# Weight pieces of the last feed-forward by VectorE and ScalarE alone, more unread matmuls, last sums signalled by group

### What does this kernel compute?

```python
x = delta_rule_attention(q, k, v, beta)       # 4 batches, 8 heads, 768 steps, head dim 48 -> x[3072, 384]
...
# routed experts: each token whose skip score is above 0 goes to one of 8
h = np.maximum(xc[mask] @ w1[e], 0.0)         # 384 -> 1024
y[mask] = gate_w[mask, None] * (h @ w2[e])    # 1024 -> 384
out[do_compute] = xc + y
...
# last feed-forward, all 3072 tokens
h = np.maximum(x @ w_in, 0.0)                 # 384 -> 2048
return (h * h @ w_out).astype(np.float32)     # 2048 -> 384
```

### Which lines change?

The GpSimd sums (`whole`) are gone. ScalarE makes the high 16-bit part of the first layer's weights from the 32-bit high part. VectorE then computes what is left of the 32-bit high part (`rest_part`) and adds the 32-bit low part to it (`low_in`), two operations where there was one; for the second layer's weights it is one, as before (`low_out`). VectorE's extra work of a block is split: some of it (`between`) stands between the square and the low part of the hidden block, some (`behind`) behind them. The unread matmuls grow from 38 to 54 behind the routing and from 8 to 15 ahead of the first expert's transposes, and 7 new ones stand behind these transposes. In the last tile each of the four groups of 128 tokens signals its sum, and is drained and stored on its own, by ScalarE and VectorE in turn. The places of the 16-bit weights in memory change with it, TensorE waits for the second layer's pieces one by one, and one transpose of the first tile moves from block 12 to block 13.

```diff
@@ -70,7 +70,8 @@
     return out


-TURNS_ROUTED, TURNS_GATHERED, TURNS_BETWEEN = 38, 8, 52
+TURNS_ROUTED, TURNS_GATHERED, TURNS_BETWEEN = 54, 15, 52
+TURNS_ROWS = 7
 R_ONES = 0
 R_ID = R_ONES + P
 R_THR = R_ID + P
@@ -91,7 +92,7 @@
 HIDDEN = 2.0 ** -62
 UNSCALE = 2.0 ** 31
 EXPONENTS = float(268 << 23)
-TURNED = [(11, 12, 14)] + [(7, 9, 11)] * (NC - 1)
+TURNED = [(11, 13, 14)] + [(7, 9, 11)] * (NC - 1)
 IN, OUT = 0, 1


@@ -1049,16 +1050,20 @@
...
-        w_in_hi_at, w_in_lo_at = places
+        w_in_hi_at, w_in_lo_at, raw_at = places
         half_bytes = 4 * HALF
-        homes = [(over("w_in16_a", F16, w_in_lo_at), over("w_out16_a", F16, w_in_hi_at)),
-                 (over("w_in16_b", F16, w_in_hi_at + half_bytes), over("w_out16_b", F16, w_in_lo_at + half_bytes))]
-        plain = [(over("w_in_whole", F32, w_in_hi_at), raw[:, 0]), (raw[:, 0], raw[:, 1])]
+        first_hi = sb("w_in16_hi_a", [P, HALF], F16)
+        homes = [[(first_hi[:], over("w_in16_lo_a", HALF, F16, w_in_lo_at)),
+                  (over("w_out16_hi_a", HALF, F16, w_in_hi_at), over("w_out16_lo_a", HALF, F16, w_in_hi_at + half_bytes // 2))],
+                 [(over("w_in16_hi_b", HALF, F16, w_in_lo_at + half_bytes // 2), over("w_in16_lo_b", HALF, F16, raw_at + 4096)),
+                  (over("w_out16_hi_b", HALF, F16, w_in_hi_at + half_bytes),
+                   over("w_out16_lo_b", HALF, F16, w_in_hi_at + half_bytes + half_bytes // 2))]]
+        rest = [over("w_in_rest_a", HALF, F32, w_in_hi_at), raw[:, 0]]

         hb = [ctx.enter_context(nc.psum_tensor(f"h{n}", [P, 512], F32)) for n in range(2)]
         acc = [ctx.enter_context(nc.psum_tensor(f"acc{n}", [P, 512], F32)) for n in range(4)]
@@ -1081,16 +1086,20 @@
...
         def w16(part, which, half):

-            return homes[half][which][:, part * HALF:(part + 1) * HALF]
+            return homes[half][which][part]
+
+        def w32(w, which, half, cols):
+            return w[which][:, half, cols].bitcast(F32)

         def nth(which, half, chunk):

@@ -1174,9 +1183,15 @@
                 for a in (0, 2, 1, 3):
                     sp.wait_ge(m_drained[a // 2], 2 * t + a % 2 + 1)
                     sp.dma_start(out[t][:, a], rows_out[:, a]).then_inc(stored, 16)
-            with sp.Fori(0, NC // 2) as j:
+            with sp.Fori(0, NC // 2 - 1) as j:
                 tile(2 * j, 0)
                 tile(2 * j + 1, 1)
+            tile(NC - 2, 0)
+            sp.wait_ge(m_t_full, 3 * NC)
+            load_rows(1, 1)
+            for a in range(4):
+                sp.wait_ge(last_drained[a % 2], a // 2 + 1)
+                sp.dma_start(out[NC - 1][:, a], rows_out[:, a]).then_inc(stored, 16)
             sp.wait_ge(stored, 64 * NC)
             for par in range(2):
                 sp.wait_ge(x2_in[par], 16 * (NC // 2 + 1))
@@ -1253,21 +1268,7 @@
                                    row_scale[:, t % 2].unsqueeze(2).broadcast_to([P, 4, DM]), ALU.mult)\
                     .then_inc(rows_scaled, 1)

-            def whole(half, chunk):
-
-                pool.tensor_tensor(plain[half][IN][:, third(chunk)], w_hi[0][:, half, third(chunk)].bitcast(F32),
-                                   w_lo[0][:, half, third(chunk)].bitcast(F32), ALU.add).then_inc(w_summed, 1)
-
-            pool.wait_ge(both_ready, 1)
-            pool.wait_ge(m_h_full, 8)
-            for c in range(3):
-                whole(0, c)
-            scale_rows(1)
-
-            pool.wait_ge(w16_lo_ready, 6)
-            for c in range(3):
-                whole(1, c)
-            for t in range(2, NC):
+            for t in range(1, NC):
                 scale_rows(t)


@@ -1334,15 +1335,14 @@

             def high_part(which, half, chunk):

-                if which == IN:
-                    act.wait_ge(w_summed, 3 * (half + 1))
-                elif half == 0:
-                    act.wait_ge(w16_lo_ready, 3)
-                act.activation(w16(0, which, half)[:, third(chunk)], plain[half][which][:, third(chunk)], ACT.Copy,
+                if which == OUT:
+                    act.wait_ge(w16_lo_ready, 3 if half == 0 else 9)
+                w = raw[:, half, third(chunk)] if which == OUT else w32(w_hi, IN, half, third(chunk))
+                act.activation(w16(0, which, half)[:, third(chunk)], w, ACT.Copy,
                                scale=w_scale[:, which:which + 1]).then_inc(w16_hi_ready, 1)

-            HIGH = {9: ((IN, 0, 0), (IN, 0, 1)), 10: ((IN, 0, 2),), 12: ((OUT, 0, 0), (OUT, 0, 1)), 13: ((OUT, 0, 2),),
-                    18: ((IN, 1, 0), (IN, 1, 1)), 19: ((IN, 1, 2),), 20: ((OUT, 1, 0), (OUT, 1, 1)), 21: ((OUT, 1, 2),)}
+            HIGH = {9: ((IN, 0, 0), (IN, 0, 1)), 10: ((IN, 0, 2),), 13: ((OUT, 0, 0), (OUT, 0, 1)), 14: ((OUT, 0, 2),),
+                    16: ((IN, 1, 0),), 18: ((IN, 1, 1),), 19: ((IN, 1, 2),), 23: ((OUT, 1, 0), (OUT, 1, 1)), 24: ((OUT, 1, 2),)}

             def drain(t):
                 act.wait_ge(m_acc_full, t + 1)
@@ -1370,7 +1370,11 @@
                         act.wait_ge(scales_ready, 1)
                     for part in HIGH.get(n, ()):
                         high_part(*part)
-            drain(NC - 1)
+            act.wait_ge(stored, 64 * (NC - 1))
+            for a in (0, 2):
+                act.wait_ge(last_acc_full, a + 1)
+                act.activation(rows_out[:, a], acc[a][:, 0:DM], ACT.Copy, scale=out_scale[:, (NC - 1) % 2, a:a + 1])\
+                    .then_inc(last_drained[0], 1)

         @block.vector
         def _(dve):
@@ -1508,11 +1512,27 @@
                                                scalar=w_back[:, OUT:OUT + 1], in1=row_back[:, par],
                                                op0=ALU.mult, op1=ALU.mult))

-            def low_part(which, half, chunk):
-
-                dve.wait_ge(w16_hi_ready, nth(which, half, chunk))
-                dve.scalar_tensor_tensor(out=w16(1, which, half)[:, third(chunk)], in0=plain[half][which][:, third(chunk)],
-                                         scalar=w_scale[:, which:which + 1], in1=w16(0, which, half)[:, third(chunk)],
+            def rest_part(half, chunk):
+
+                dve.wait_ge(w16_hi_ready, nth(IN, half, chunk))
+                dve.scalar_tensor_tensor(out=rest[half][:, third(0 if half else chunk)], in0=w32(w_hi, IN, half, third(chunk)),
+                                         scalar=w_scale[:, IN:IN + 1], in1=w16(0, IN, half)[:, third(chunk)],
+                                         op0=ALU.mult, op1=ALU.subtract).then_inc(w16_rest, 1)
+
+            def low_in(half, chunk):
+
+                dve.wait_ge(w16_rest, 3 * half + chunk + 1)
+                dve.scalar_tensor_tensor(out=w16(1, IN, half)[:, third(chunk)], in0=w32(w_lo, IN, half, third(chunk)),
+                                         scalar=w_scale[:, IN:IN + 1], in1=rest[half][:, third(0 if half else chunk)],
+                                         op0=ALU.mult, op1=ALU.add).then_inc(w16_lo_ready, 1)
+                if half == 1:
+                    dve.wait_ge(w16_lo_ready, nth(IN, half, chunk))
+
+            def low_out(half, chunk):
+
+                dve.wait_ge(w16_hi_ready, nth(OUT, half, chunk))
+                dve.scalar_tensor_tensor(out=w16(1, OUT, half)[:, third(chunk)], in0=raw[:, half, third(chunk)],
+                                         scalar=w_scale[:, OUT:OUT + 1], in1=w16(0, OUT, half)[:, third(chunk)],
                                          op0=ALU.mult, op1=ALU.subtract).then_inc(w16_lo_ready, 1)

             def drain(t):
@@ -1525,14 +1545,32 @@
                         ins = dve.tensor_copy(rows_out[:, a], acc[a][:, 0:DM])
                     ins.then_inc(m_drained[1], 1)

-            SEARCH = {0: (0,), 1: (1,), 2: (2, 3), 3: (4, 5), 4: (6, 7), 5: (8, 9), 6: (10, 11)}
-            LOW = {10: ((IN, 0, 0), (IN, 0, 1)), 11: ((IN, 0, 2),), 13: ((OUT, 0, 0),), 14: ((OUT, 0, 1),), 15: ((OUT, 0, 2),),
-                   19: ((IN, 1, 0),), 20: ((IN, 1, 1),), 21: ((IN, 1, 2),),
-                   22: ((OUT, 1, 0),), 23: ((OUT, 1, 1),), 24: ((OUT, 1, 2),)}
-
-            def weights16(n):
-                for piece in SEARCH.get(n, ()):
-                    w_search(piece)
+            def between(n):
+
+                if n < 7:
+                    w_search(max(n, 2 * n - 2))
+                if n == 8:
+                    dve.wait_ge(units_spread, 1)
+                    chain(dve.tensor_copy(w_unit[:], tb[0][:, 0:2]))
+                    chain(dve.tensor_scalar(w_back[:], w_unit[:], 2.0 ** -14, None, ALU.mult))
+                    dve.tensor_scalar(w_scale[:].bitcast(I32), w_unit[:].bitcast(I32), -1.0, EXPONENTS,
+                                      ALU.mult, ALU.add).then_inc(scales_ready, 1)
+                    dve.wait_ge(scales_ready, 1)
+                if n in (10, 11, 12):
+                    rest_part(0, n - 10)
+                if n in (14, 15):
+                    low_out(0, n - 14)
+                if n in (19, 20, 22):
```

(71 more changed lines are left out.)

### What did one profiled run look like?

The page is one execution under the profiler, slowest core; times in us unless marked ns, Lnnn a source line. Parts: engine busy times, 40 slices in busy tenths (PEclk is TensorE's granted clock), DMA queues, the critical chain, the costliest instruction groups (busy, mean ns, idle before and its releaser), DMA issues.

```text
span 947.9 us, 27501 instructions
## 1 busy us (share of the span) xinstructions
PE 911.5 (96%) x11717; PEld 700.0 (74%) x11718; DVE 550.5 (58%) x1063; ACT 457.4 (48%) x815; POOL 344.9 (36%) x316
## 2 busy tenths in 40 slices
PE   8999999999999998899999997999999999999998
PEld 4889888898888884899999786965555555555554
DVE  5666767668676663365465676766354454444332
ACT  5666666666666662345545432544333333333332
POOL 6555566675576663356646403140010010000000
PEclk9999999999999999899999999999999999999999
DMA  7343343545324311256557520020020020200200
GB/s 214 106 118 109 106 116 120 172 111 175 103 79 119 92 36 34 65 187 230 182 217 245 186 67 1 1 67 1 1 67 1 1 67 1 67 1 1 67 1 34
DMA packets 39232, 84.58 MB, mean 89 GB/s; under 512 B 9656, under 2 KB 29786, under 8 KB 36816
## 3 DMA queue, kind: packets, MB, share of 16 engines
q1 hardware_dynamic: 36176, 77.89, 26.3%
q0 software_dynamic: 2944, 5.05, 1.5%
HBM read 67.16 MB, written 17.42 MB: 89 GB/s over the span
## 4 chain that ended last, share of the span: by engine, by line
PE 85%; DVE 8%; issue 2%; ACT 2%; DMA 2%; POOL 1%; DVEq 0%; POOLq 0%
PE acc L1720 19%; PE h L1698 18%; PE h L1602 7%; PE acc L1616 7%; PE bX L822 4%; PE bX L839 3%; PE bU L843 3%; PE mb L896 3%; PE yb L905 3%; PE yb L912 3%; PE kb L933 3%; PE gB L862 2%; PE gA L862 2%; DVE X L668 2%; PE mb L920 2%
## 5 line engine op out<-in xcount | busy, mean ns | idle before, releaser
L1561 DVE SCALAR_TENSOR_TENSOR sqr<-h,relu 128x512 f32<-128x512 f32 x96 | 66.2, 690 | 118.8 <-ACT relu L1362 118.7
L668 DVE TENSOR_TENSOR X<-bX,cst 128x512 f16<-128x512 f32 x120 | 82.7, 689 | 89.4 <-PE bX L822 89.4
L1362 ACT ACTIVATE relu<-h 128x512 f32<-128x512 f32 x96 | 57.3, 597 | 148.0 <-PE h L1698 147.7
L1565 DVE TENSOR_TENSOR hl<-sqr,hh 128x512 f16<-128x512 f32 (+1 forms) x96 | 75.1, 783 | 66.8 <-ACT hh L1364 66.8
L1364 ACT ACTIVATE hh<-sqr 128x512 f16<-128x512 f32 (+1 forms) x96 | 60.5, 630 | 95.0 <-DVE sqr L1561 95.0
L391 ACT ACTIVATE T<-bX 128x512 f16<-128x512 f32 x96 | 57.1, 595 | 79.3 <-PE bX L839 79.1
L1252 POOL TENSOR_TENSOR rows_in<-rows_in,row_scale 128x1536 f32<-128x1536 f32 x5 | 13.7, 2746 | 201.5 <-DVE row_scale L1497 201.5
L1720 PE MATMUL acc<-w_out_a,hh 128*128 128x384 f16 x320 | 78.0, 326 | 1.1 <-DVE rows_out L1525 1.1
L1720 PE MATMUL acc<-w_out_b,hh 128*128 128x384 f16 x320 | 78.1, 326 | 0.0
L391 ACT ACTIVATE TT<-bU 128x512 f16<-128x512 f32 x120 | 71.6, 596 | 0.7 <-PE bU L843 0.7
L1698 PE MATMUL h<-xh,w_in_a 128*128 128x512 f16 x240 | 71.5, 380 | 0.0
(11 more groups left out here) (217 smaller groups left out, 2273.2 us busy)
## 6 DMA issues: line engine op xcount, KB each, us to landing
raw<-wts SPq DMA_DIRECT2D x18, 1536.0 KB, 6.8
kq<-kqT SPq DMA_DIRECT2D x24, 448.0 KB, 4.0
R<-kv SPq DMA_DIRECT2D x24, 384.0 KB, 4.4
x_rows<-xs SPq DMA_DIRECT2D x48, 192.0 KB, 4.2
rows_in<-x_rows SPq DMA_DIRECT2D x8, 768.0 KB, 4.6
kn<-k_rows SPq DMA_DIRECT2D x24, 192.0 KB, 3.0
out<-rows_out SPq DMA_DIRECT2D x24, 192.0 KB, 2.0
raw_w<-first_w SPq DMA_DIRECT2D x24, 128.0 KB, 3.6
```

The lines of the kernel that those rows point to most:

```text
L668: dve.tensor_tensor(of_blocks(X[:, lev], lev, 0), in_blocks(bX, lev), mask.unsqueeze(1).broadcast_to([P, H, *mask.shape[1:]]), ALU.mult).t ...
L1561: dve.scalar_tensor_tensor(out=sqr[:, f % 2], in0=hb[f % 2][:], scalar=0.0, in1=relu[:, f % 2], op0=ALU.max, op1=ALU.mult).then_inc(m_sqr, 1)
L1565: dve.tensor_tensor(lo, sqr[:, f % 2], hi, ALU.subtract).then_inc(m_lo, 1)
```

### What were the times without the change?

| what | before |
|---|---|
| time, median of 3 runs | 949.84 us |
| the profiled execution's own time | 949.71 us |
| its span | 947.9 us |
| TensorE busy (PE) | 911.5 us, 96% |
| VectorE busy (DVE) | 550.5 us, 58% |
| ScalarE busy (ACT) | 457.4 us, 48% |
| GpSimd busy (POOL) | 344.9 us, 36% |
| mean granted TensorE clock | 0.994 of full |
| TensorE idle behind the attention stage's last matmul | 3.64 us |
| 38 unread matmuls ahead of that | 8.36 us |
| 8 unread matmuls behind it (L1625) | 3.64 us |
| TensorE idle between the first expert's transposes and its first matmul | 1.52 us |
| a block in the first tile, TensorE (9 + 12 matmuls) | 2.10 + 2.11 us |
| a block in later tiles, TensorE | 1.94 + 1.95 us |
| in a block of the first tile, VectorE: square, wait, low part, two search pieces | 0.68, 0.70, 0.69, 2.34 us |
| low 16-bit piece 128x1024, VectorE (L1514) | 1.28 us |
| sum of two parts 128x1024, GpSimd (L1258), 578.0 to 585.4 and 622.4 to 629.9 us | 2.4 us |
| `top` L1475 and `top` L1476 (2x1), `diag` L1544 (2x2), VectorE | 0.14, 1.80, 2.27 us |
| last matmul ends; last drains (two of each engine) | 943.2 us; 943.26 to 944.4 us |

### What was expected?

TensorE was taken to bound the kernel, 911.5 of 947.9 us busy. Waits 7.6, clock 1.5, routed experts' start 1.7 and tail 1.5 us sum to 12.3 us, giving 937.5 us, between 935.5 and 941 us.

### What happened to the run time?

Run time went down by 1.3%.

| | before | after |
|---|---|---|
| time, median | 950.23 us (4 runs) | 938.16 us (936.78 to 938.89, 4 runs) |
| span of the profiled execution | 947.9 us | 935.9 us |
| TensorE busy | 911.5 us, 96% | 912.7 us, 98% |
| GpSimd busy | 344.9 us | 330.0 us |
| mean granted TensorE clock | 0.994 | 1.0 |

The ratio of the times is 0.9871, with a 95% interval of 0.9852 to 0.989: 12.1 us less, 12.0 us between the two profiled spans.

The account below looks back on a forecast made before the run.

Parts of the forecast that it names:

- The waits in the first tile and the drain: Last layer's first tile: TensorE's waits for diagonal (5.2 us), maxima (1.3 us) and VectorE's drain (1.1 us) all go, 7.6 us.
- The clock as a price of its own: Behind the idle time in the last layer's first tile: twelve matmuls took 3.59 us against 2.11 us, 1.5 us to gain.
- A search piece in VectorE's wait for the high part: Last layer's first tile: one of each two search pieces fills VectorE's 0.7 us wait, so maxima come some 2 us earlier.
- The start of the routed experts: First 36 matmuls take 6.05 us against 4.33 us at full clock; unread matmuls gain 1.7 us if the clock stays granted.
- The tail: After the last matmul: with a signal per group three stores go earlier, one drain stands behind the last sum, 1.5 us.
- VectorE's 18 weight pieces for 12: Added VectorE pieces, up to 1.3 us each, against TensorE's about 4 us per block and VectorE's 3.9 us; counted as nothing.
- The strongest way to slower: VectorE falls behind before tile two's first matmul and second half: 15.6 us lost, time 953 us; chance of slower 0.02.

### Why was the prediction right?

The time fell by 12.1 us (950.23 to 938.16 us, ratio 0.9871, 0.9852 to 0.989); 937.5 us was predicted, from a sum of 12.3 us. The main cause is that GpSimd no longer adds weights while VectorE works out the weight scale: TensorE had stood still for 5.2 us behind VectorE, and then run 12 matmuls in 3.6 us instead of 2.3 us. With the additions only held back until the scale was there (and the 16-bit pieces made of them one block later), the time of the kernel before fell by 7.4 us. That the sum comes within 0.2 us of the measured gain is partly luck: one term was twice too large, 0.3 us came where no term has it (between the experts and the first tile), and four executions of the kernel after spread over 2.1 us.

**The waits in the first tile and the drain, predicted at 7.6 us, and the clock behind them, predicted at 1.5 us.** Right: the traces hold 8.2 us around the diagonal and 1.1 us at the drain, 9.3 us for a forecast of 9.1 us. The mechanism is shown: with GpSimd's sums only held back, in the kernel before, VectorE's operations took 0.69, 0.15 and 0.22 us instead of 1.79, 1.80 and 2.27 us, the wait fell from 5.2 to 0.4 us, and the time from 950.34 to 942.92 us. With additions that nobody reads put back into the kernel after, a wait of 2.6 us came back, and 942.55 us. VectorE's slow operations end as a GpSimd addition ends (583.12 and 585.43 us, with additions ending at 583.1 and 585.42 us), while the reduction of a 2x128 piece out of a partial-sum bank (0.27 us), an operation with one 2x1 input (0.14 us) and the square (0.68 us), which reads one of its inputs out of such a bank, are as quick as ever. The Trainium skill, page SBUF — State Buffer, section Who interferes with whom, has this rule: a VectorE instruction with two inputs in SBUF (the on-chip memory) contends with a GpSimd instruction that reads SBUF, one in a two-port mode contends with GpSimd too, and whichever is issued second blocks until the first is done. The trace agrees, for the 2x1 operation with two inputs as well: the price is the rest of GpSimd's addition (2.3 to 2.8 us each), not the size of VectorE's work. The 2x2 operation was held up in the same way; in which mode it ran, no trace shows.

**The clock as a price of its own, predicted at 1.5 us of those 9.1 us.** Right, with 1.3 us measured: with 22 unread matmuls in the wait and nothing else changed, VectorE stayed as slow and the 12 matmuls took 2.30 us instead of 3.59 us; the time fell by 1.8 us (0.9976, 0.996 to 0.9992). Granted 0.5 is 1.2 GHz, 1.0 is 2.4 GHz.

**A search piece in VectorE's wait for the high part, forecast to bring the maxima some 2 us earlier and so to take away the 1.3 us wait for them.** Right. Alone in the kernel before it took that wait and 1.6 us of the wait for the diagonal, since the sums started earlier with it, and gave 1.4 us back in clock: 1.5 us in the trace, 3.0 us by the times (0.9957 to 0.9981). With all of VectorE's extra work moved behind again in the kernel after, 2.3 us of waits came back, the maxima 1.3 us of it, and the time was 942.41 us, 4.3 us more; the other 2 us are not explained.

**The start of the routed experts, predicted at 1.7 us from unread matmuls that hold the clock.** This term was mis-sized: 0.8 us. The unread matmuls did hold the clock, and the first 36 matmuls took 4.43 us instead of 6.05 us, with 2.1 us of lead at the first expert's first sums. What failed is the step from there to the end. In the second expert ScalarE, working in order, waited 4.2 us instead of 2.5 us for the load of the next weights' second half, with a hidden part behind it that TensorE needed: TensorE waited 0.6 and 0.5 us, and 1.3 us of lead was gone before 532 us. With the hidden parts put ahead of the pieces that wait for the load, both waits went, and the stage ended 1.6 us earlier; by the times (937.51 us) this is not told from the kernel after. With the unread matmuls taken back to the old numbers the kernel after took 938.95 us, 0.8 us more, with overlapping intervals. The load itself is only partly explained: its data landed 8.6 us behind its issue, where none of the eight loads of the same stretch of the kernel before took over 7.6 us, and it was issued 2.1 us earlier. That is open.

**In the kernel before, the same numbers of unread matmuls brought nothing** (950.32 against 950.34 us, ratio 0.9992 to 1.0019). In the profiled execution 1.1 us of lead behind the experts was lost at once: behind 2.0 us of idle time 52 unread matmuls ran at a granted clock of 0.57 from 532 to 536 us and took 13.68 us instead of 12.06 us. They ended at 544.6 us, while the load of the first tile's rows had been issued at 538.6 us and landed 4.3 us later, so the rows had waited some 1.7 us. The same idle time left the clock at 1.00 in other executions. Part of the spread of the times may come from there; how much wasn't settled, since with the idle time filled the clock was full in five of six executions and the six still ran from 937.41 to 941.78 us.

**The tail, predicted at 1.5 us from a signal, a drain and a store for each of the last four groups.** Right: 1.5 us, from 4.7 to 3.1 us behind the last matmul, with this part alone as with all. By the times alone it is not told from nothing (0.9965 to 1.0003).

**VectorE's 18 weight pieces for 12, counted as nothing.** Right: no wait of TensorE for a 16-bit piece stands in any trace, not even with all of them behind the low part. The strongest way to slower, 15.6 us of such waits, did not come.

### What carries over to other kernels?

Where a chain of tiny operations on VectorE stands between TensorE and its next work, look at what GpSimd runs at that moment: three operations that take 0.15 to 0.7 us alone took 5.9 us, and holding the GpSimd work back gained 7.4 us where moving one search piece of VectorE's gained 3.0 us. Price a gap of TensorE as idle time and clock apart; unread matmuls buy only the second, and only as long as they end when the data comes. A lead won early is worth what the next in-order engine behind a load lets through: follow it to the next stages in the trace before you count it.

### What was not expected of the hardware?

A 2.0 us gap of TensorE lowered its clock in some executions and not in others: in the 4 us from 532 us on it was granted 0.57 with the new numbers of unread matmuls in the kernel before, and 1.00 in the kernel before itself, behind the same idle time. Two gaps of 0.8 and 1.0 us near 544 us gave 0.79 in one kernel, and gaps of 0.6 and 1.0 us there left it at 1.00 in another.

A load that was issued 2.1 us earlier landed only 0.3 us earlier (8.6 us for its landing, the longest of the eight, where its counterpart in the kernel before took 6.9 us). Both were issued 0.9 us behind the start of a write of expert rows, so the distance to that write does not explain it.
